# PE's order at the beginning of a short half: one first-MLP down group and three product groups placed elsewhere

### Which function is being tuned?

```python
g   = h - tanh(h)            # h = mixed @ moe_w_in        first MLP
mid = g @ moe_w_out
P   = a[0] + a[1]*h + a[2]*h**2 + a[3]*h**3    # h = mid @ moe2_w_in, second MLP
Q   = 1 + |b[0]|*|h| + |b[1]|*h**2
out = (P / (Q + 1e-6)) @ moe2_w_out
```

### What was edited?

In the short loop the down group of chunk 7 of the half before, which stood in the long loop behind its last up group, is issued behind the first up group. The three product groups, which stood behind the first, second and third up groups, are issued behind the second, fourth and fifth.

```diff
+                    before = n - 1 if half == 0 else n
                     for cc in range(HALF):
                         if has1(n):
...
                             up(0, half * HALF + cc, hid[:, cc % 4, :], hid1_ready)
-                        if has2(left) and cc < LAG2:
-                            down2_chunk(left, left_c - LAG2 + cc)
+                        if has1(before) and cc == 0:
+                            mlp1_down(before, 1 - half, HALF - 1)
+                        if has2(left) and cc in (1, 3, 4):
+                            down2_chunk(left, left_c - LAG2 + (1, 3, 4).index(cc))
...
                         if has1(n):
-                            if cc < 2 or cc == HALF - 1:
+                            if cc < 2:
                                 mlp1_down(n, half, cc)
                             if 1 <= cc < HALF - 2:
                                 mlp1_down(n, half, cc + 1)
```

### What does the profiler show before the change?

One profiled execution on the slowest core, in us unless ns is written; L12 is line 12 of the kernel. 1 busy time (PEld: TensorE's weight loads), 2 busy tenths in 40 slices (PEclk: granted clock), 3 DMA queues, 4 the chain that ended last, 5 costly groups with the idle time before them and its releaser, 6 DMA issues.

```text
span 1409.8 us, 20285 instructions
## 1 busy us (share of the span) xinstructions
PE 1295.0 (92%) x6016; PEld 1056.4 (75%) x6016; DVE 1143.7 (81%) x1753; ACT 1211.6 (86%) x1956; POOL 979.5 (69%) x716
## 2 busy tenths in 40 slices
PE   2699999999999999999999999999999999999976
PEld 1578777777878777877777877877787877787764
DVE  7758888787897878888787888878789887788877
ACT  3468998989899898989989899998989989898877
POOL 6387687767868677687767768776786867744422
PEclk9899999999999999999999999999999999999999
DMA  6300000000000000000000000000000000000000
GB/s 177 119 6 32 1 17 27 11 31 11 31 0 11 31 11 31 11 31 0 11 31 11 31 0 18 24 11 31 11 31 0 11 31 12 1 12 0 1 12 12
DMA packets 12256, 31.57 MB, mean 22 GB/s; under 512 B 1220, under 2 KB 7490, under 8 KB 11712
## 3 DMA queue, kind: packets, MB, share of 16 engines
q1 hardware_dynamic: 11936, 31.19, 6.9%
q10 hardware_dynamic: 288, 0.00, 0.0%
HBM read 24.89 MB, written 6.29 MB: 22 GB/s over the span
## 4 chain that ended last, share of the span: by engine, by line
issue 35%; POOL 35%; DVE 11%; PE 10%; ACT 7%; POOLq 1%; DMA 0%; ACTq 0%; DVEq 0%; SPq 0%
POOL g_lo L254 9%; POOL prod L174 9%; POOL work L269 8%; POOL mix_sum L162 7%; PE acc L423 4%; DVE work L555 2%; DVE hid L549 2%; DVE work L542 2%; POOL mix_sum L174 2%; DVE work L612 1%; ACT g L321 1%; DVE g L571 1%; PE hid L396 1%; ACT L321 1%; PE hid L397 1%
## 5 line engine op out<-in xcount | busy, mean ns | idle before, releaser
L269 POOL TENSOR_TENSOR work<-work 128x512 f32<-128x512 f32 x256 | 331.3, 1294 | 220.4 <-ACT work L359 218.8
L254 POOL TENSOR_TENSOR g_lo<-g,g_hi 128x512 fp32r<-128x512 f32 x256 | 329.9, 1301 | 189.7 <-ACT g_hi L299 189.0
L423 PE MATMUL acc<-down,work 128*128 128x192 f32 x2048 | 390.2, 334 | 44.6 <-DVE work L555 44.4
L423 PEld LDWEIGHTS acc<-down,work 128*128 128x128 f32 x2048 | 335.1, 190 | 105.3 <-DVE work L555 97.0
L396 PE MATMUL hid<-in_hi,up_hi 128*128 128x512 f32 x512 | 242.9, 474 | 43.5 <-DVE work L612 25.8
L571 DVE TENSOR_TENSOR g<-hid,g 128x512 f32<-128x512 f32 x256 | 171.1, 687 | 122.6 <-ACT g L321 121.5
L608 DVE TENSOR_TENSOR work<-work,hid 128x512 f32<-128x512 f32 x256 | 174.6, 682 | 97.8 <-ACT work L359 97.2
L321 ACT ACTIVATE g<-hid 128x512 f32<-128x512 f32 x256 | 149.6, 596 | 82.2 <-PE hid L400 76.0
L354 ACT ACTIVATE work<-hid,neg 128x512 f32<-128x512 f32 x256 | 197.0, 770 | 18.9 <-PE hid L400 18.5
L398 PE MATMUL hid<-in_hi,up_lo 128*128 128x512 f32 x512 | 204.5, 399 | 0.0
L397 PE MATMUL hid<-in_lo,up_hi 128*128 128x512 f32 x512 | 204.3, 399 | 0.0
(11 more groups left out here) (76 smaller groups left out, 1891.6 us busy)
## 6 DMA issues: line engine op xcount, KB each, us to landing
x_rows<-in_x SPq DMA_DIRECT2D x14, 960.0 KB
out<-res SPq DMA_DIRECT2D x16, 384.0 KB, 2.3
work<-in_moe_w_in SPq DMA_DIRECT2D x2, 1024.0 KB, 11.4
work<-in_moe_w_in SPq DMA_DIRECT2D x4, 512.0 KB, 12.1
taps<-in_weight_gen SPq DMA_DIRECT2D x16, 112.0 KB, 2.0
work<-in_moe_w_out SPq DMA_DIRECT2D x1, 1536.0 KB, 18.1
down<-in_moe_w_out SPq DMA_DIRECT2D x1, 1536.0 KB, 10.1
x_rows<-in_x SPq DMA_DIRECT2D x1, 768.0 KB
```

The costliest lines, as they stand in the source:

```text
L254: nc.gpsimd.tensor_tensor(g1_lo[:, cc, :], g1[:, cc % G_SLOTS, :], g1_hi[:, cc, :].bitcast(F32), ALU.subtract).then_inc(lo1_ready, 1)
L269: nc.gpsimd.tensor_tensor(quad[:, jj % W_SLOTS, :], quad[:, jj % W_SLOTS, :], lin[:, jj % A_SLOTS, :], ALU.add).then_inc(q_ready, 1)
L423: mm = nc.tensor.matmul(acc2[:, t // 2, t % 2 * D:(t % 2 + 1) * D], acts[:, t * P:(t + 1) * P], down2[:, c, :], start=(c == 0 and t % 2 == ...
```

### How long did it take before?

| | |
|---|---|
| median of 3 runs | 1412.16 us (1412.15 to 1412.18) |
| the profiled execution's own time | 1411.61 us |
| its span | 1409.8 us |
| granted TensorE clock, mean | 0.991 |
| PE busy (matmuls) | 1295.0 us, 92% |
| ACT busy | 1211.6 us, 86% |
| DVE busy | 1143.7 us, 81% |
| POOL busy | 979.5 us, 69% |
| PE waiting for DVE's line 555 before product groups | 44.4 us in 71 waits |
| PE waiting for DVE's line 612 before up groups | 25.8 us in 33 waits |

### What happened to the run time?

Run time went up by 1.4%.

The changed kernel takes 1431.8 us (median of 4 runs, 1430.42 to 1435.4) against 1412.16 us before: the ratio is 1.0145 with a 95% interval of 1.0125 to 1.0165, so it is slower by about 20 us. The profiled execution took 1435.4 us, the slowest of the four, with a span of 1433.6 us. The number of matmuls is the same (6016), and PE's busy share fell from 92% to 91% (1300.2 of 1433.6 us): PE stands idle more.

The account below looks back on a forecast made before the run. PE in a short loop was taken as paced by DVE; about 1.3 us more PE work behind DVE's last finish, about half absorbed by slack, loses 0.68 us in each of 29 halves, 20 us: 1432 us, range 1417 to 1438.

Parts of the forecast that it names:

- That DVE's finish would not move: Short loop: DVE's finish of the last second-MLP chunk (714.04) stays, as its chain on ACT doesn't wait for PE.
- That the fourth up group waits for the same finish, through its PSUM bank: Short loop on PE: the fourth up group needs DVE's last finish, because its PSUM bank holds the last reciprocal.
- About 1.3 us more work behind the finish: PE behind DVE's last finish: two product groups instead of one with five up groups, 1.27 us more than 7.25 us.
- That about half arrives, 0.68 us in a half: End of the short loop: slack takes about half of the 1.3 us, leaving 0.68 us lost in a half.
- The other slack that the prediction named: PE's later wait of 0.68 us for the second MLP's table load, before the up group at 731.45.
- 29 halves, 20 us: Some 29 halves have both loops; 0.68 us lost in each gives 20 us, or 1432 us.
- That both waits would only move to the third and fourth up group: PE's waits of 0.63 and 0.38 us, before the second and third product groups, move to these up groups; neither goes away.
- That the moved down group changes little: Down group moved into the short loop: PE had no wait there, and it stays in front of the same waits.
- The way to the other side, earlier third and fourth tanh letting the table load come 0.4 us earlier: If ACT paces the short loop's end, tanh up to 1.27 us earlier saves 12 us: 1400 us; chance of faster 0.10.

### Why was the prediction right?

The prediction was slower, 1432 us; measured was 1431.8 us. The main cause: one product group of PE no longer fills the time between DVE's finishes of the last two second-MLP chunks, and stands behind the later one instead. PE idles in that time and does the group later, so that its last up group of the short loop ends 1.28 us later. Moving that single group back to between the two finishes, with everything else as in the changed kernel, took the time from 1431.8 to 1395.05 us, 36.75 us or 1.27 us for each of 29 halves. Against the kernel before only about half of this is a loss, since with that group between the two finishes the rest of the change gains 19 us (1395.05 against 1413.86 us).

**That DVE's finish would not move: right.** It comes 4.67 us after ACT's tanh table load in both traces. The things it hangs on (ACT's last exponential, the table load and the first tanh) are not moved by PE's new order.

**That the fourth up group waits for the same finish, through its PSUM bank: right.** It starts 0.05 us behind that finish in the changed kernel, after a wait of 1.29 us. A product group placed between the two finishes was free, because the next up group in PE's order had to wait for its bank anyhow.

**About 1.3 us more work behind the finish: right.** The last up group ended 1.28 us later, counted from the table load.

**That about half arrives, 0.68 us in a half: right in size, but partly by luck.** 0.67 us arrived in the half that was read. The slack was 0.61 us: ACT's last tanh ran 0.94 us behind PE's last up group before and 0.33 us after. The prediction took the 0.94 us as a lag that could shrink, without saying why it was there, and took "about half" without working it out. The traces show the reason for this half. Before, ACT's cast of an earlier chunk waited 0.50 us for a subtraction on DVE that stood behind DVE's tap work, and the last tanh stands behind that cast. In the changed kernel the tap work starts as before (10.28 us after the tanh table load, 10.30 us before), but PE's sixth up group and its tanh come 1.28 us later (11.10 instead of 9.82 us), when the tap work is nearly done, so ACT's wait is gone and part of PE's lateness with it. Where there is no tap work there is no such slack: two short stretches near the end grew from 13.30 us to 14.59 and 14.60 us, by the whole 1.3 us. In the halves of the other kind, where DVE works on the first MLP's result (mid) in this place, the stretch grew from 13.95 to 14.59 us; that this work makes the slack there is read from the traces and was not tested. The other slack that the prediction named, PE's later wait of 0.68 us, shrank to 0.28 us, but the long stretches took as long as before. When one more product group was put behind the finish (1489.7 us), the slack was used up, and 1.30 us of it arrived in each half with an undisturbed clock.

**29 halves, 20 us: right.** The 29 short stretches on ACT, from its tanh table load to its table load for the second MLP, grew by 424.7 - 404.3 = 20.4 us, the 28 long ones between them by 0.1 us. The medians differ by 19.6 us.

**That both waits would only move to the third and fourth up group: wrong in place, without effect on the time.** The third up group has no wait listed. PE instead waits 0.85 us ahead of the second up group, for a numerator of DVE, since the first product group no longer stands in front of it. This wait costs nothing that was measured: behind it PE still waits for DVE's last finish. It is there, 0.84 us long, in the 1395.05 us kernel too.

**That the moved down group changes little: right.** Moved alone it gave 1413.18 us, ratio 0.9997 (0.9988 to 1.0007) to the kernel before; with the product groups moved alone the kernel took 1433.13 us, ratio 1.0143.

**The way to the other side, earlier third and fourth tanh letting the table load come 0.4 us earlier: not what set the end here, though such a gain exists.** In the changed kernel the third tanh does come 0.91 us earlier and the fourth 1.30 us earlier, counted from the tanh table load, and the table load for the second MLP still comes 0.67 us later. The end of the loop hangs on the chunks behind them: the fifth tanh, which DVE's tap work follows, does not move (8.65 us before, 8.63 us after). With the second product group put back between the two finishes the fifth tanh comes 1.29 us earlier (7.36 us), the tap work too, PE's last up group ends as before the change, and the table load comes 0.61 us earlier than before in the half read (13.41 against 14.02 us). The whole took 1395.05 us, 1.2% less than before. In the two stretches without tap work that kernel gained nothing (13.30 and 13.29 us against 13.30 us).

### What carries over to other kernels?

When an engine waits twice in a row for another engine's results, work that fits between the two waits is free there, and behind the second one it costs its length, less the slack of the engine that comes next (here 0.61 of 1.28 us, and none where the tap work is absent). To judge a reordering, take the last outside event that doesn't move, and count the work that stands between it and the next handover, before and after; the number and length of the listed waits mislead, as the 0.85 us wait that cost nothing shows. An operation that others need early (here the up group with its bank) goes ahead of filler, but only as far as there is filler left for every wait.

### What was not expected of the hardware?

When two product groups were taken from ahead of DVE's last finish, PE waited three times at the beginning of a short loop, 0.84, 0.64 and 1.69 us. In 12 of 29 halves its matmuls then ran slower: the same fourth up group and two product groups took 752.45 + 3.66 - 750.46 = 5.65 us instead of 708.47 + 2.76 - 707.21 = 4.02 us, and the granted clock was 0.57 over 4 us, a mix of the two levels of 2.4 and 1.2 GHz. In the other halves nearly the same waits (1.71 us in the one shown) were followed by a clock of 1.00. Of the 12, 11 are second halves of a block; nothing here shows why. A DMA transfer in the background alone does not decide it: 4 halves with a DMA share of 0.45 to 0.50 kept a clock of 1.00, and 3 with a share of at most 0.01 lost it. By the lengths of the short stretches, the lowered clock made up about 20 of the 58 us by which that kernel lay above the changed one.

The Trainium skill, in "TensorE: Matmul & The Clock Gate", part 1 (the HAM clock gate), says that the throttled clock is the default and that activity releases it; the drop right behind waits of PE agrees with that, but the 17 halves with nearly the same waits and a clock of 1.00 show that the length of the waits alone does not decide it. In the changed kernel, with waits of 0.85 and 1.29 us, the granted clock is 1.00 from 100 to 1300 us, so the clock has no part in its loss there.
